# One run of seven block products across two pairs of hidden chunks, with all 36 down steps behind it

### What does this kernel compute?

```python
def _moe_ref(x, w_gate, w1, w2):          # x 1152x512, w1 8x512x1024, w2 8x1024x512
    ...                                    # P: gates, 8 rounds of row and column normalisation
    for e in range(E):
        h = np.maximum(x @ w1[e], 0.0)     # "up"
        ye = h @ w2[e]                     # "down"
        out += P[:, e:e + 1] * ye
```

### Which lines change?

TensorE now runs products 5, 6 and 7 of one pair and 1 to 4 of the next in a row, and all 36 down steps behind them; the first and the last pair still take half of the down steps after product 4. ScalarE copies product 6 to `m_d[:, 1]`, and VectorE reads that copy for both of its sums, in another order; `s6_done` says that the bank of product 6 is free. The hidden blocks come in another order, and ScalarE does the last block's ReLU behind its copy of the next pair's first product.

```diff
-                for chunk, half in ((0, 0), (1, 0), (0, 1), (1, 1)) if in_order else ((0, 0), (1, 1), (0, 1), (1, 0)):
-                    pe.wait_ge(hs_lo, 4 * number(e, p) + {(0, 0): 1, (0, 1): 2, (1, 1): 3, (1, 0): 4}[chunk, half])
+                for chunk, half in ((0, 0), (1, 0), (0, 1), (1, 1)) if in_order else ((0, 0), (0, 1), (1, 0), (1, 1)):
+                    pe.wait_ge(hs_lo, 4 * number(e, p) + {(0, 0): 1, (0, 1): 2, (1, 0): 3, (1, 1): 4}[chunk, half])
...
-            def products(e, p, downs, count):
+            def products(e, p, downs, count, halves=False):
...
-                        while given[0] < (count // 2 if n == FIRST else count):
+                        while given[0] < (count // 2 if n == FIRST and halves else count):
...
-                    pe.wait_ge(s2_done, 2 * g)
+                    pe.wait_ge(s6_done, g)
                 product(1, HB_BANK, x(0, X_1), w(0, 0))
                 pe.wait_ge(t_lo_done, g + 1)
                 if not begin:
-                    pe.wait_ge(c_done, 4 * g)
+                    pe.wait_ge(c_done, 4 * g - 1)
...
-            def hidden_pair(e, p, following=True):
+            def last_hidden(done, p):
+
+                act.wait_ge(c_done, 4 * done)
+                nc.scalar.activation(hidden_of(h_hi, p, 1, 1), m_r[:, 2, 0:BT], ACT.Relu).then_inc(hs_hi, 1)
+
+            def hidden_pair(e, p, following=True, first=False):
...
                 copy(m_r[:, 0, 0:BT], ps[:, HB_BANK, 0:BT]).then_inc(s1_done, 1)
+                if not first:
+                    last_hidden(g, p - 1)
...
+                act.wait_ge(prod, PRODUCTS * g + 6)
+                act.wait_ge(s2_done, 2 * g)
+                copy(m_d[:, 1, 0:BT], ps[:, HB_BANK, 0:BT]).then_inc(s6_done, 1)
                 act.wait_ge(c_done, 4 * g + 2)
                 nc.scalar.activation(hidden_of(h_hi, p, 0, 1), m_r[:, 3, 0:BT], ACT.Relu).then_inc(hs_hi, 1)
                 act.wait_ge(c_done, 4 * g + 3)
-                nc.scalar.activation(hidden_of(h_hi, p, 1, 1), m_r[:, 2, 0:BT], ACT.Relu).then_inc(hs_hi, 1)
-                act.wait_ge(c_done, 4 * g + 4)
                 nc.scalar.activation(hidden_of(h_hi, p, 1, 0), m_r[:, 1, 0:BT], ACT.Relu).then_inc(hs_hi, 1)
...
                 v_.tensor_tensor(h12, odd, h22, ALU.add).then_inc(c_done, 1)
-                dve.wait_ge(prod, PRODUCTS * g + 6)
-                v_.tensor_tensor(h22, even, h22, ALU.add).then_inc(c_done, 1)
-                v_.tensor_tensor(u2, even, u2, ALU.add).then_inc(s2_done, 1)
-                low(2, 0, 1, h12)
+                dve.wait_ge(s6_done, g + 1)
+                v_.tensor_tensor(u2, m_d[:, 1, 0:BT], u2, ALU.add).then_inc(s2_done, 1)
                 dve.wait_ge(prod, PRODUCTS * g + 7)
                 dve.wait_ge(s2_done, 2 * g + 2)
                 v_.tensor_tensor(u2, odd, u2, ALU.add).then_inc(c_done, 1)
+                dve.wait_ge(c_done, 4 * g + 2)
+                v_.tensor_tensor(h22, m_d[:, 1, 0:BT], h22, ALU.add).then_inc(c_done, 1)
                 if begin:
                     add(0)
                     add(1)
-                low(3, 1, 1, h22)
-                low(4, 1, 0, u2)
+                low(2, 0, 1, h12)
+                low(3, 1, 0, u2)
+                low(4, 1, 1, h22)
```

More of the change, by code:

```diff
@@ L190, in build @@
         prod, s1_done, s2_done, s3_done = sem("prod"), sem("s1_done"), sem("s2_done"), sem("s3_done")
-        s0_done = sem("s0_done")
+        s0_done, s6_done = sem("s0_done"), sem("s6_done")
         c_done, hs_hi, hs_lo = sem("c_done"), sem("hs_hi"), sem("hs_lo")
@@ L1142, in down_pair @@
                         seen.add(t)
-                        if (chunk, half, r) == ((1, 1, 2) if in_order else (1, 0, 2)):
+                        if (chunk, half, r) == (1, 1, BLK - 1):
                             last.then_inc(w_used, 2)
@@ L1250, in _ @@
             steps_down = 2 * 2 * BLK * 3
-            products(FROM, 0, last_plain_downs(), (2 * BLK - skip_bc(FROM - 1)) * 3 * 2)
+            products(FROM, 0, last_plain_downs(), (2 * BLK - skip_bc(FROM - 1)) * 3 * 2, halves=True)
             with pe.Fori(FROM, E - 1) as e:
@@ L1255, in _ @@
             for p in range(NP - 1):
-                products(E - 1, p + 1, down_pair(E - 1, p), steps_down)
+                products(E - 1, p + 1, down_pair(E - 1, p), steps_down, halves=p == NP - 2)
             (u0, token0, _, width0), (u1, token1, _, width1) = units_of(0)
@@ L1654, in _ @@
             x_sum_hi(2, x_whole(m_a, 0))
-            with act.Fori(FROM, E - 1) as e:
+            for p in range(NP):
+                hidden_pair(FROM, p, first=p == 0)
+            with act.Fori(FROM + 1, E - 1) as e:
                 for p in range(NP):
@@ L1659, in _ @@
                 hidden_pair(E - 1, p, following=p < NP - 1)
+            last_hidden(PAIRS, NP - 1)
             def x2_high(t):
```

### What did one profiled run look like?

One profiled execution on the slowest core, in us unless ns is written; L12 is line 12 of the kernel. 1 busy time (PEld: TensorE's weight loads), 2 busy tenths in 40 slices (PEclk: granted clock), 3 DMA queues, 4 the chain that ended last, 5 costly groups with the idle time before them and its releaser, 6 DMA issues.

```text
span 1214.1 us, 19552 instructions
## 1 busy us (share of the span) xinstructions
PE 1182.4 (97%) x6644; PEld 1061.5 (87%) x6644; DVE 893.9 (74%) x1551; ACT 696.0 (57%) x1252; POOL 658.1 (54%) x402
## 2 busy tenths in 40 slices
PE   5888999999999999999999999999999999999998
PEld 5777989899999998999889999999999988998877
DVE  7999997988988951456756665656565648887876
ACT  7777766677777654442343333333333337887776
POOL 4867876565666668753497666666666630000000
PEclk8899999999999999999999999999999999999999
DMA  8034334243342332332232232222222122222230
GB/s 183 26 93 153 106 104 148 70 130 103 104 139 72 113 104 88 122 113 72 92 115 96 70 95 69 95 69 88 61 94 69 44 77 71 70 74 84 87 130 36
DMA packets 148391, 113.16 MB, mean 93 GB/s; under 512 B 30688, under 2 KB 122848, under 8 KB 148320
## 3 DMA queue, kind: packets, MB, share of 16 engines
q1 hardware_dynamic: 148320, 112.24, 29.8%
HBM read 105.14 MB, written 7.08 MB: 92 GB/s over the span
## 4 chain that ended last, share of the span: by engine, by line
PE 87%; DVE 11%; issue 2%; ACT 0%; POOL 0%; DMA 0%; DVEq 0%
PE ps L1106 17%; PE ps L935 15%; PE ps L948 15%; PE ps L1167 14%; PE ps L1292 8%; PE ps L1236 8%; DVE top L1771 5%; DVE work L1773 5%; PE ps L820 3%; PE ps L800 2%; PE ps L764 2%; PE ps L815 1%; PE ps L1048 0%; PE ps L1226 0%; PE ps L751 0%
## 5 line engine op out<-in xcount | busy, mean ns | idle before, releaser
L2203 POOL TENSOR_TENSOR w_lo<-w_raw,w_hi 128x1024 fp32r<-128x1024 f32 x90 | 219.2, 2435 | 130.5 <-ACT w_hi L1319 67.0
L1319 ACT ACTIVATE w_hi<-w_raw 128x1024 fp32r<-128x1024 f32 (+1 forms) x172 | 179.8, 1046 | 0.6 <-DMA w_raw<-in_k 0.6
L1771 DVE MAX8 top<-work 128x8 f32<-128x576 f32 x216 | 152.2, 746 | 0.0
L935 PE MATMUL ps<-x_hi,w_hi 128*128 128x384 f32 (+3 forms) x384 | 128.7, 335 | 1.2 <-POOL x_lo L2198 0.9
L935 PE MATMUL ps<-x_hi,w_lo 128*128 128x384 f32 (+3 forms) x384 | 127.4, 332 | 0.0
L935 PE MATMUL ps<-x_lo,w_hi 128*128 128x384 f32 (+3 forms) x384 | 127.2, 331 | 0.0
L1928 DVE SCALAR_TENSOR_TENSOR h_lo<-m_r,h_hi 128x384 fp32r<-128x384 f32 x96 | 115.7, 1207 | 1.2
L2246 POOL TENSOR_TENSOR w_lo<-w_raw,w_hi 128x1024 fp32r<-128x1024 f32 x24 | 58.0, 2417 | 108.0 <-ACT w_hi L1319 108.0
L1106 PE MATMUL ps<-w_hi,h_lo 128*128 128x512 f32 x296 | 116.2, 392 | 0.0
L1106 PE MATMUL ps<-w_lo,h_hi 128*128 128x512 f32 x296 | 116.0, 392 | 0.0
L1106 PE MATMUL ps<-w_hi,h_hi 128*128 128x512 f32 x296 | 115.4, 390 | 0.0
(11 more groups left out here) (212 smaller groups left out, 3279.3 us busy)
## 6 DMA issues: line engine op xcount, KB each, us to landing
w_raw<-in_moe_w SPq DMA_DIRECT2D x288, 256.0 KB, 2.9
w_raw<-in_moe_w_in SPq DMA_DIRECT2D x32, 256.0 KB, 2.7
w_raw<-in_moe_w_out SPq DMA_DIRECT2D x32, 256.0 KB, 3.0
spill<-y_out SPq DMA_DIRECT2D x5, 768.0 KB, 4.5
y_in<-spill SPq DMA_DIRECT2D x5, 768.0 KB, 4.4
vones<-in_v SPq DMA_DIRECT2D x8, 256.0 KB, 5.6
q_parts<-in_q SPq DMA_DIRECT2D x8, 256.0 KB, 4.1
out<-acc SPq DMA_DIRECT2D x8, 256.0 KB, 2.8
```

Of the source, the lines that this page charges most:

```text
L935: last = nc.tensor.matmul(ps[:, bank, 0:w], wt[:, s, 0, c * P:(c + 1) * P], xt[:, c, token:token + w], start=(n == 0), stop=(n == len(term ...
L1319: return nc.scalar.activation(dst, src, ACT.Copy)
L1771: last = v_.max(top[:, b, op // 2, :], src)
L2203: g_.tensor_tensor(w_lo[:, s, :, :].rearrange("p a n -> p (a n)"), w_raw[:, s, :, :].rearrange("p a n -> p (a n)"), w_hi[:, s, :, :].rearr ...
```

### What were the times without the change?

| what | value |
|---|---|
| measured time, median (lowest to highest) | 1217.52 us (1215.28 to 1217.56) |
| the profiled execution's own time / its span | 1215.87 us / 1214.1 us |
| TensorE (PE) busy, whole span | 1182.4 us (97%) |
| VectorE (DVE) / ScalarE (ACT) / GpSimd (POOL) busy | 893.9 / 696.0 / 658.1 us |
| 800 to 850 us: PE / DVE / ACT / POOL busy, granted clock | 50.00 / 32.79 / 18.76 / 35.48 us, 1.00 |
| block products (L1167), matmuls from 623.0 to 989.8 us | 1008 |
| down steps (L1106), matmuls from 627.3 to 1007.9 us | 888 |

### What happened to the run time?

The edit hardly moved the run time (+0.22%).

The changed kernel took 1218.52 us (median of 14 runs, 1217.77 to 1220.09), against 1216.01 us for the kernel before in the same rounds (1215.28 to 1217.56): ratio 1.0022, 95% interval 1.0014 to 1.0030. The profiled execution took 1219.66 us, span 1217.9 us. The stage from product one of the first pair to the transposes behind the last is 3.42 us longer in the profiles: 623.20 to 994.28 us before, 623.48 to 997.98 after. The profiled execution of the changed kernel is one of the longer of its fourteen, and lies 3.79 us above that of the kernel before; the medians differ by 2.51.

What follows compares the result with a forecast made beforehand. TensorE was taken to set the pace, with no matmul removed: 0.9 us saved at turns against 2 to 3 us of new waits, net about +2 us. Forecast 1219.5 us, range 1215.5 to 1226.0.

Steps and rivals of the forecast that it cites:

- the turns: TensorE's switches between paired block products and down steps; the prediction counted two a pair instead of four.
- the mechanism named as likeliest: Product two waits for product seven's bank, freed by a copy and two adds: 0.1 to 0.15 us a pair, 2 to 3 in all.
- the two likeliest outcomes: Forecast for the whole kernel: within 0.2% of the kernel before, chance 0.45; slower by more, chance 0.40.
- The mis-sized term: In the chain freeing product seven's bank: VectorE starts 0.13 us after a copy's end.
- The mechanism given for the other side: SBUF-only add meets GpSimd, takes 0.82 us instead of 0.56; each pair waits about 0.4 us, kernel 1226 us.
- The saving: TensorE's fewer switches between products and down steps: estimated 0.04 us a pair, 0.9 us over some 22 pairs.
- 3.2 us "on `acc`": Between about 623 and 1008 us: read as the only idle time before matmuls of the two lines, 3.2 us in all.

### Why the forecast held, and where its mechanism did not

The main cause of the 2.5 us: in eleven of the 24 pairs GpSimd's weight sums are under way when VectorE begins the add on ScalarE's copy of product six. The add reads two tiles in SBUF and then takes 0.8 to 1.1 us instead of 0.56. The next product two waits for the bank that this chain frees, 0.4 us a pair, 4.7 us in all in the profile; about a microsecond saved at the turns stands against it, and the profiled execution was one of the longer. With ScalarE's split of the next up weights moved before one ReLU, so that GpSimd is done in time, the waits were 0.5 us and the kernel took 1216.04 us, 0.9997 of the kernel before (0.9988 to 1.0006); the change alone is at 1.0022 (1.0014 to 1.0030).

- **The total was right, the mechanism named as likeliest was not.** The prediction said 1219.5 us, 2 more than its 1217.52 for the kernel before, and the medians of all runs differ by 2.5: on the border between the two likeliest outcomes, within 0.2% (0.45) and slower (0.40). It had this from a wait of 0.1 to 0.15 us in every pair, because the chain of copy and two adds (2.12 us and a signal) is longer than products seven and one (2.08 us). That the sum came out is luck: no wait of that kind was found, and eleven waits of 0.4 us stood in its place. Where GpSimd is not in the way the chain fits. In the pair whose product six began its last matmul at 808.34 us the copy began at 808.71, the adds at 809.24 and 809.84, and product two's first weight load at 810.45: 2.11 us, where the prediction had 2.17 to 2.22. The load came some 0.03 us late and its matmul in step, at 810.59, 0.17 behind the one before. The mis-sized term is the gap from the copy's end to the add, taken as 0.13 us from the add on product two's copy; here it was 0.04. (The add on product two's copy still begins 0.12 us behind it in the changed kernel, 812.44 to 812.56, so the figure belonged to another add.)
- **The mechanism given for the other side was the one at work.** The prediction put a collision of the SBUF-only add with GpSimd at about 0.4 us a pair, and at 1226 us if every pair met it. The size was right (0.4 us), though from two errors that cancel: the add took 1.01 us rather than 0.82, and the chain without GpSimd cost nothing rather than 0.1 to 0.15. Only eleven of the 24 pairs waited.
- **Which pairs, the prediction did not ask.** In two of an expert's four pairs VectorE first adds an earlier result to the output (2.06 us for three tiles in one such pair), so that its next add runs beside GpSimd and takes 2.03 us. ScalarE's ReLU, and the weight split behind it, then wait 3.40 us, and GpSimd 2.47. The lateness costs nothing where it arises; it lands in the next run of products.
- **The saving was there, and small.** A pair without a wait takes 15.52 to 15.54 us against 15.58 before, close to the 0.04 us estimated. With ScalarE's split moved ahead and the waits nearly gone, the stage took 370.66 us (622.67 to 993.33) against 371.08 for the kernel before. That 0.42 us lies inside the interval of the runs, so that no gain is shown.
- **The run of seven products is needed for the loss, and so is GpSimd's timing.** With TensorE's old order and the new copies the add took 1.08 us on average, no product waited for it, and the kernel took 1217.03 us (ratio 1.0000 to 1.0018). With the split ahead of the ReLU and GpSimd's weight sums held back to product six, so that they run beside the add, the kernel took 1230.23 us, and fifteen products waited 12.1 us for that chain.
- **One reading of the prediction was wrong, and nothing hung on it.** It took 3.2 us "on `acc`" for idle time before matmuls; in the view they are the time that VectorE's additions waited for the down steps. No matmul of the two kinds waited at all.
- **Whoever begins first keeps its time.** With GpSimd's weight sums held back to product five, the add 0.02 us ahead of GpSimd's operation took 0.56 us, and the operation 1.13 instead of 0.74; the add 0.15 us behind one took 1.01. The Trainium skill, page "SBUF — State Buffer", section "Who interferes with whom", says that a VectorE instruction with two inputs in SBUF contends with a GpSimd instruction that reads SBUF. The same page of the Trainium skill, section "SBUF: two separate sides", says that whichever of the two starts first has the shared ports for its whole length and the other is blocked. The traces agree: 0.56 and 1.01 us for the two orders of the same two operations. The Trainium skill also says, on the same page under "Who interferes with whom", that with at most one SBUF input, outside the two-port modes, there is no contention. The traces agree: the add that takes product seven from PSUM took 557 to 560 ns in every pair, also at 841.34 us, beside a GpSimd operation that ran from 840.97 to 841.90.

### What carries over to other kernels?

When a run of dependent work is packed closer, list each step of the chain that now stands on the path, and ask for each which other engine can stretch it; here that was one add whose two inputs both lie in SBUF, beside GpSimd. Then look for what sets the other engine's timing: an in-order queue that puts a wait ahead of unrelated work passes lateness on to an engine that seemed to have slack. A chain that ends just when it is needed has no room for a term that varies by 0.4 us.

### What did the runs show of the hardware?

A stretched add does not pay for its whole duration behind the other. With GpSimd's weight sums held back to product five, an operation of GpSimd begun at 713.39 us ended at 714.13, 0.59 us after VectorE's add had begun, and the add ended 0.42 us later. Alone it takes 0.56. In the changed kernel itself all twelve stretched adds ended 0.41 or 0.42 us behind the GpSimd operation, whether they took 0.79 us or 1.89. So the duration of such an add in the profile holds a wait, and tells when GpSimd ended.
